# A unit's attention products in two insertions between the large products instead of five, with the new keys' products in the val bank

**Trace summary.** One profiled execution on the slowest core, in us unless ns is written; L12 is line 12 of the kernel. 1 busy time (PEld: TensorE's weight loads), 2 busy tenths in 40 slices (PEclk: granted clock), 3 DMA queues, 4 the chain that ended last, 5 costly groups with the idle time before them and its releaser, 6 DMA issues.

```text
span 1062.9 us, 25961 instructions
## 1 busy us (share of the span) xinstructions
PE 1033.9 (97%) x10320; PEld 890.9 (84%) x10320; DVE 653.7 (61%) x1711; ACT 505.6 (48%) x1134; POOL 6.8 (1%) x34
## 2 busy tenths in 40 slices
PE   7889999999999999999999999999999999999998
PEld 6777778788878878888888888999989999999897
DVE  7999987888788878887876344333324333343333
ACT  6776666556555555556555434332323323233222
POOL 2000000000000000000000000000000000000000
PEclk9999999999999999999999999999999999999999
DMA  6641102111211121121200610101001010010000
GB/s 179 196 136 39 39 17 68 39 39 39 70 39 42 48 59 49 50 54 60 48 17 2 228 69 25 35 1 60 1 1 60 1 60 1 1 59 0 30 0 30
DMA packets 65699, 52.91 MB, mean 50 GB/s; under 512 B 29233, under 2 KB 58033, under 8 KB 65585
## 3 DMA queue, kind: packets, MB, share of 16 engines
q1 hardware_dynamic: 65152, 51.04, 16.4%
q10 hardware_dynamic: 432, 0.30, 0.1%
HBM read 41.88 MB, written 9.44 MB: 48 GB/s over the span
## 4 chain that ended last, share of the span: by engine, by line
PE 79%; DVE 11%; ACT 6%; issue 3%; DVEq 0%; POOL 0%; ACTq 0%; POOLq 0%
PE psum L786 24%; PE psum L788 23%; PE psum L787 23%; ACT rz L974 3%; PE psum L618 2%; DVE rd L1315 1%; PE psum L610 1%; PE psum L694 1%; DVE w_lo L1471 1%; PE psum L699 1%; DVE g_lo L1471 1%; PE psum L728 1%; PE psum L767 1%; DVE state L1386 1%; PE psum L771 1%
## 5 line engine op out<-in xcount | busy, mean ns | idle before, releaser
L949 ACT CAST g_hi<-g_full 128x512 fp32r<-128x512 f32 x168 | 104.2, 620 | 361.6 <-PE psum L788 207.2
L1471 DVE TENSOR_TENSOR g_lo<-g_full,g_hi 128x512 fp32r<-128x512 f32 x168 | 115.8, 689 | 220.4 <-ACT g_hi L949 220.4
L786 PE MATMUL psum<-x_hi,w_hi 128*128 128x512 f32 x432 | 177.4, 411 | 2.3 <-issue 1.3
L788 PE MATMUL psum<-x_hi,w_lo 128*128 128x512 f32 x432 | 169.6, 393 | 0.0
L787 PE MATMUL psum<-x_lo,w_hi 128*128 128x512 f32 x432 | 169.2, 392 | 0.0
L788 PE MATMUL psum<-w_hi,g_lo 128*128 128x384 f32 x384 | 128.9, 336 | 0.0
L786 PE MATMUL psum<-w_hi,g_hi 128*128 128x384 f32 x384 | 128.8, 335 | 0.0
L787 PE MATMUL psum<-w_lo,g_hi 128*128 128x384 f32 x384 | 128.6, 335 | 0.0
L974 ACT ACTIVATE rz<-rd,head_mask 96x256 f32<-96x256 f32 x220 | 100.0, 503 | 21.6 <-DVE rd L1315 21.2
L786 PEld LDWEIGHTS psum<-x_hi,w_hi 128*128 128x128 f32 x432 | 81.5, 189 | 19.8 <-issue 2.1
L1536 DVE SCALAR_TENSOR_TENSOR g_full<-psum,g_full 128x512 f32<-128x512 f32 x96 | 65.9, 687 | 52.1 <-ACT g_full L1198 52.1
(11 more groups left out here) (139 smaller groups left out, 1792.5 us busy)
## 6 DMA issues: line engine op xcount, KB each, us to landing
w_raw<-in_moe_w_out SPq DMA_DIRECT2D x7, 768.0 KB, 7.7
vt<-in_v SPq DMA_DIRECT2D x48, 96.0 KB
vn<-in_v SPq DMA_DIRECT2D x48, 96.0 KB, 2.6
x_scratch<-x_out SPq DMA_DIRECT2D x18, 256.0 KB, 2.3
x_in<-x_scratch SPq DMA_DIRECT2D x6, 768.0 KB, 4.7
out_y<-o_sb SPq DMA_DIRECT2D x5, 768.0 KB, 4.0
rt<-in_r SPq DMA_DIRECT2D x39, 96.0 KB
kt<-in_k SPq DMA_DIRECT2D x39, 96.0 KB
```

What stands on the lines that cost most here:

```text
L786: mm(o, a_hi, b_hi, start=first, stop=False, skip_group_check=True)
L788: return mm(o, a_lo, b_hi, start=False, stop=last, skip_group_check=True)
L949: return nc.scalar.copy(hi, src).then_inc(ready, 1)
L1471: return tt(lo, src, hi.bitcast(F32), SUB).then_inc(ready, 1)
```

**Timings so far.**

| | before |
|---|---|
| time, median of 3 (range) | 1065.53 us (1064.57 to 1066.27) |
| the profiled execution: time; span | 1064.42 us; 1062.9 us |
| TensorE products, busy | 1033.9 us (97%) |
| VectorE, busy | 653.7 us (61%) |
| ScalarE, busy | 505.6 us (48%) |
| chain that ended last, by engine | TensorE 79%, VectorE 11%, ScalarE 6% |
| granted TensorE clock, mean | 0.997 |

**Task.**

```python
# r, k, v, w: (B=4, H=8, S=768, D=48); u: (8, 48)
for t in range(S):
    cur = einsum('bhd,bhe->bhde', u[None] * kt, vt)
    y[:, :, t] = einsum('bhd,bhde->bhe', rt, state + cur)
    state = wt[:, :, :, None] * state + einsum('bhd,bhe->bhde', kt, vt)
x = y.transpose(0, 2, 1, 3).reshape(3072, 384)
x = (sigmoid(x @ w_gate) * (x @ w_val)) @ w_out      # d_ff 1536
h = maximum(x @ w_in, 0.0)                           # d_ff 2048
out = (h * h) @ w_out2
```

**Modification.** In units g > 0, TensorE's insertions after slots 0, 1, 5, 6 and 8 become two, after slots 5 and 8. The transposes rf and tb, and kg, of a unit are moved into slot 8 of the unit before it, on both sides of attend; kg goes into the bank FAR. The key_value products move from slot 1 to slot 5, ahead of the pair products, and go into the bank VAL; TensorE therefore waits, ahead of them, until VectorE has multiplied hidden block 1 of the unit out of that bank (g_ready), and ahead of the val products of slot 7 until next_state has read it. The transposes of the keys follow the pair products at once. On VectorE next_state moves from slot 4, ahead of the multiply of hidden block 1, to slot 6. On ScalarE take_kg moves from slot 1 to slot 0. In units g = 0 the slots 5 and 8 change in the same way, and kg stays ahead of slot 1. The early chunk and the second layer are not touched.

```diff
--- before.py
+++ after.py
@@ -644,10 +644,7 @@
             def pair_levels(n):
                 pe.wait_ge(taken_k.sem, taken_k.after(n, NL))
                 at_least(pe, far_ready, n)
-                for l in (6, 5, 4):
-                    pair_level(l)
-                at_least(pe, sup.sem, sup.after(n - 1, 3))
-                for l in (2, 3):
+                for l in reversed(LEVELS):
                     last = pair_level(l)
                 last.then_inc(lev_done, 1)
 
@@ -729,31 +726,28 @@
                               start=True, stop=True)
                 last.then_inc(kv_done, 1)
 
-            def attention(c, g, slot):
+            def attention(c, m, g, slot):
                 n = c * G + g
                 if slot == 1 and g == 0:
                     pe.wait_ge(xlo_ready, c * KC)
-                if slot == 0 and g > 0:
-
-                    transpose_block(rf, tr_rf, TR, [(blk.sem, blk_after(n, "rF3")), (kh_ready, n)])
-                    at_least(pe, y_ready, n)
+                    transpose_block(kg, tr_kg, TR, [(blk.sem, blk_after(n, "kG0")), (td_ready, n + 1)])
+                elif slot == 5:
+                    pe.wait_ge(g_ready, m * F1 + FPU * g + 2)
+                    key_value(n - 1, (g - 1) % 2, VAL)
+                    pair_levels(n)
+                    transpose_keys(n)
+                elif slot == 8 and g == G - 1:
+                    pe.wait_ge(kh_ready, n + 1)
+                    pe.wait_ge(ysm.sem, ysm.after(n, 7))
+                    pe.wait_ge(y_ready, n)
+                    transpose_x(c, 0)
+                    attend(n, c, g)
+                elif slot == 8:
+                    transpose_block(rf, tr_rf, TR, [(blk.sem, blk_after(n + 1, "rF3")), (kh_ready, n + 1)])
+                    pe.wait_ge(near.sem, near.after(n, 12))
                     nc.tensor.transpose(psum[0:HD, MISC, TB_COLS], tb[:, :, :], ident[:, :]).then_inc(tr_tb, 1)
-                elif slot == 1:
-
-                    transpose_block(kg, tr_kg, TR, [(blk.sem, blk_after(n, "kG0")), (td_ready, n + 1)])
-
-                    key_value(n - 1, (g - 1) % 2)
-                elif slot == 5:
-                    pair_levels(n)
-                elif slot == 6:
-                    transpose_keys(n)
-                elif slot == 8:
-                    if g == G - 1:
-                        pe.wait_ge(kh_ready, n + 1)
-                        pe.wait_ge(ysm.sem, ysm.after(n, 7))
-                        pe.wait_ge(y_ready, n)
-                        transpose_x(c, 0)
                     attend(n, c, g)
+                    transpose_block(kg, tr_kg, FAR, [(blk.sem, blk_after(n + 1, "kG0"))])
 
             def transpose_next(n, tb_bank):
 
@@ -863,10 +857,12 @@
 
                         first = g == 0 and slot == 1
                         if first:
-                            attention(c, g, slot)
+                            attention(c, m, g, slot)
+                        if slot == 7:
+                            pe.wait_ge(sup.sem, sup.after(c * G + g - 1, 3))
                         feed(m, FPU * g + slot // 3, slot % 3)
                         if not first:
-                            attention(c, g, slot)
+                            attention(c, m, g, slot)
                 transpose_rest(c, last)
                 down(m, F1 - 1)
 
@@ -1038,9 +1034,10 @@
                 n = c * G + g
                 if slot == 0:
                     take_rf(n, TR)
+                    act.wait_ge(y_done, n)
                     take_totals(n, MISC)
+                    take_kg(n, FAR)
                 elif slot == 1:
-                    take_kg(n, TR)
                     set_aside(n, 2)
                 elif slot == 2:
                     set_aside(n, 3)
@@ -1417,11 +1414,11 @@
                 elif slot == 4:
                     decay_state(n - 1, (g - 1) % G)
                     next_level(n, 6)
-                    next_state(n - 1, (g - 1) % G)
                 elif slot == 5:
                     result_in_blocks(dve, tt, n, c, g, 0)
                     feed_lo(m, FPU * g + 1)
                 elif slot == 6:
+                    next_state(n - 1, (g - 1) % G, VAL)
                     result_in_blocks(dve, tt, n, c, g, 1)
                     near_weights(n)
                 elif slot == 8:
```

**After the run.** Slower: a run takes 2.3% more time than it did.

| | before | after |
|---|---|---|
| time, median (range) | 1065.05 us (1064.21 to 1066.27) | 1089.48 us (1086.46 to 1091.48) |
| ratio, 95% interval | | 1.0226 (1.0199 to 1.0253) |
| the profiled execution: span | 1062.9 us | 1088.7 us |
| TensorE products, busy | 1033.9 us (97%) | 1042.2 us (96%) |
| VectorE; ScalarE, busy | 653.7; 505.6 us | 653.0; 506.4 us |

The change made the kernel 24.4 us slower, all of it where the 20 units run between the large products. VectorE and ScalarE do the same work in the same time.

What follows compares the result with a forecast made beforehand. The prediction took TensorE to bound this stretch, its products following almost without a gap. A loss of 8 us in 5 units g = 0 and 4 us in 15 units g > 0 was summed as about 11 us, to 1076 us, range 1067 to 1086.

Steps and rivals of the forecast that it cites:

- a term that the prediction put at nothing: TensorE's clock behind the new waits: the prediction names no such loss; its sum has only waits and savings.
- 15 units with g > 0: Units with g > 0, slot 5: a wait of about 0.5 us less 0.25 saved, 0.25 us in 15 units, 4 us.
- Units g = 0: Slot 5: multiply ends 0.65 us earlier, then new keys, pairs, key transposes; loss about 1.6 us, in 5 units 8 us.
- Steady units g > 0: Slot 5: multiply ends near 318.3, TensorE gets there at 317.8; wait about 0.5 us, less 0.25 saved.
- Three insertions fewer save 0.1 to 0.3 us: Large products behind insertions take 0.50 us, others about 0.40; saves 0.1 to 0.3 us per unit with g > 0.
- the early kg: VectorE's chain in units g > 0: kg arriving early takes out 1.58 us of idle time.
- The strongest way to the other side: Units g > 0: chain 0.6 us shorter, no wait, 0.3 us per insertion; over 13 us back, 1060 us; faster: chance 0.13.

**Why the prediction was wrong.**

The direction and the mechanism were right, the size was not: 11 us were forecast, 24.4 measured. The main cause of the outcome is the new wait ahead of the new keys' products: TensorE stands still in every unit (one pair of heads in one chunk of 128 steps; a chunk has four, g = 0 to 3) until VectorE has multiplied gate and val of the unit's hidden block 1. That is 27.2 us in 20 waits, where before it waited 8.2 us in 8 for the last keys, and the multiply stands in VectorE's list behind level 6, the last of the five levels over which ScalarE and VectorE take turns. With this multiply alone moved ahead of the last level the kernel took 1061.11 us; with the new keys' products alone put back to their old place it took 1062.75 us; with only these products and their wait put into the kernel before it took 1114.11 us (1066.18 without). Of the 13.4 us by which the forecast was short, 7.6 are a lower TensorE clock behind the waits: with the clock kept full by products that nothing reads the kernel took 1081.89 us, inside the forecast range of 1067 to 1086.

The Trainium skill, in "PSUM — Partial Sum Buffer", section "Engine vs sequencer instructions", says that VectorE's queue is strictly first in, first out. The trace agrees: in a unit g = 0 the last val product of block 1 had started at 303.61 us and ScalarE's sigmoid of the gate ended at 303.85, and the multiply, which needed nothing else, began at 308.18, behind levels 4 to 6 in VectorE's list.

Point by point, with the sums that were forecast and those that the traces give. The measured ones compare the distance from one unit's attend (its last products) to the next, before, with that in a run of the changed kernel with ten unread products ahead of each long wait, which has the waits but the full clock. The five transposes that now stand ahead of attend (0.55 us, at 0.11 each) are put back to the unit that they belong to.

| | units | forecast, us | measured, us |
|---|---|---|---|
| g = 0 | 5 | 8 | 9.3 |
| g > 0 in chunks 2 to 5 | 12 | 3 (of 4 for 15) | 4.7 |
| g > 0 in chunk 1 | 3 | 1 (of 4 for 15) | 3.3 |
| lower clock behind the long waits | | 0 | 7.6 |
| sum | | 12, taken as 11 | 24.9 (by the medians 24.4) |

- The step that failed most is a term that the prediction put at nothing, without a reason: its sum has the waits and what is saved, and takes every product at full clock. Behind six of the seven waits of 2.6 us or more the granted clock fell to 1.2 GHz for some us. With ten unread products of 0.22 us each in those waits, which shorten no wait, the mean clock went from 0.984 to 0.998 and the time from 1089.48 to 1081.89 us. The Trainium skill says in "TensorE: Matmul & The Clock Gate", section "What's actually happening", that the array's clock is gated between 1.2 and 2.4 GHz by how busy it has been; the trace agrees, with 0.66 of full clock in the 4 us from 308 us on, behind 2.87 us of idle time. A reader of the profile before could have seen the danger: it has one such fall, 0.79 over 112 to 120 us, behind a wait of 1.59 us:

```profile
112.00:120.00 8.00, 7.36 (x148) 6.14 (x149) 7.60 (x22) 5.58 (x16) 0.00 (x0) 0.79 0.02 5
```

- "15 units with g > 0" were taken as alike. Those of chunk 1 are not: there ScalarE and VectorE also split weights (w_hi, w_lo). A cast holds up ScalarE's part of level 6, one split stands ahead of that level in VectorE's list and one between it and the multiply. The timeline of the unit g = 1 of chunk 1, after:

```profile
112.65 0.61 ACT L945 CAST w_hi<-w_raw 128x512 fp32r<-128x512 f32 x1
112.82 0.68 DVE L1468 TENSOR_TENSOR w_lo<-w_raw,w_hi 128x512 fp32r<-128x512 f32 x1
113.16 0.91 ACT L970 ACTIVATE rz<-rd,head_mask 96x256 f32<-96x256 f32 x2
...
114.59 0.41 DVE L1320 TENSOR_TENSOR kd<-kd,total 96x256 f32<-96x256 f32 x1
114.92 0.68 DVE L1468 TENSOR_TENSOR w_lo<-w_raw,w_hi 128x512 fp32r<-128x512 f32 x1
115.52 0.68 DVE L1480 TENSOR_TENSOR g_full<-g_full,psum 128x512 f32<-128x512 f32 x1
...
116.25 1.60 PE L725 MATMUL psum<-vn,kh 128*96 128x96 f32 x8 [3.61 <-DVE g_full L1480]
```

  The wait is 3.61 us, and 3.11 in the unit behind it, where 0.5 was forecast. The profile before already showed these units to be late: TensorE waited 1.59 and 1.19 us there for the last keys. (The 3.3 us in the table are uncertain both ways. 1.5 of them are a pause of TensorE that the run with ten unread products alone has in that second unit; what it waited for there stays open, and since no other run has it, these 1.5 us may belong to the clock's row. The fall of the clock that the kernel before has in this chunk, up to 1.7 us by 0.79 over 8 us, hides as much of what the waits cost.)
- Units g = 0: the loss of 1.6 us each (new keys, pairs and key transposes begin only when the multiply ends, and that comes just 0.65 us earlier) was nearly right (9.3 us in 5 units, 1.9 each).
- Steady units g > 0, those of chunks 2 to 5: a wait of 0.5 us less 0.25 saved was forecast. A unit g = 2 there took 24.30 us before, 24.72 after, and 24.00 with the multiply moved ahead. So the stall costs 0.72 us and the change saves 0.30. The wait that the profile shows, 0.49 us, is less than the stall: it counts from the modelled end of the product before, 0.39 us behind its start, where the next one could start after 0.23; that makes 0.16 of the 0.23 us between them, and the rest stays open.
- "Three insertions fewer save 0.1 to 0.3 us" was right, at its upper end, and so was the claim that the early kg (the transposes of the decayed keys) shortens the chain: with all transposes at their old places the steady wait was 1.67 us, and VectorE had its 1.58 us of idle time back.
- The strongest way to the other side (no wait in g > 0, each saved insertion worth 0.3 us, 1060 us) did not come, since the wait was there.

**What to carry to other kernels.**

When products are moved behind a new wait, look for what stands ahead of the awaited instruction in its engine's own list, in every phase of the kernel: here the data was there 4 us earlier in units g = 0, and moving one multiply turned a change of +2.3% into one of -0.4%. When the bounding engine gets a new wait, price the clock behind it too: here it added 7.6 us to the other 16.8. A filler of known length ahead of the wait tells the clock's cost from the wait's, if it is shorter than the wait.

**What the runs showed of the hardware.**

- The clock does not fall by the length of a wait alone. After the change, of two units g = 0 with a wait of 2.77 us, that at 415 us was followed by a clock of 0.50 over 416 to 420 us, and that at 522 us by none. With the multiply moved ahead, two waits of 2.2 and 2.3 us in chunk 1 left the clock full. The times after scatter more than those at full clock: 1086.46 to 1091.48 us, against 1081.54 to 1082.67 with the ten unread products.
- A 128x128 product of f32 operands takes 0.22 us and has two records in the trace that start 0.11 us apart (40 records for 20 products, 4.47 us); a count of records is not a count of products.
